# Low parts of six of eight weight pieces made by TensorE in place of VectorE

### Which function is being tuned?

```python
# attention: q, k, v, a_re, a_im of (4, 8, 768, 48), for every step t
scale = np.minimum(mag, 0.999) / (mag + 1e-06)      # mag = |a|
S = a[t] * S + outer(k[t], v[t])                    # complex decay, per channel
y[t] = q[t] @ real(S)
# first network: (3072, 384) @ (384, 2048), softplus, @ (2048, 384)
h = x @ w_in
g = np.maximum(h, 0.0) + np.log1p(np.exp(-np.abs(h)))
x = g @ w_out
# second network
h = (x @ w1) * (x @ w2) @ w3
out = h @ w_out2
```

### Which lines change?

Two 128x128 matrices are made at the start: `one` has ones on its diagonal, `neg` minus ones (fp32r). For pieces 0 to 5, TensorE adds `one` times the raw piece and `neg` times its high part in the three banks of `ps_2`, and ScalarE copies the sum to the low part. Pieces 6 and 7 keep VectorE's subtraction. The rows of the folded matrix use other PSUM banks, with a wait for their eviction from row 5 on. The load of piece 6 is issued behind the stacked keys of tile 0. The reuse of a raw buffer waits for `raw_rd`, which TensorE counts. Steps of tile 1's preparation on VectorE move ahead of the first masking.

```diff
-        ps_w34 = [ps_2[:, 0, 0:DM], ps_2[:, 1, 0:DM], ps_2[:, 2, 0:DM], ps_p[:, 0, 0:DM], ps_p[:, 1, 0:DM],
-                  ps_ay[:, 1, 0:DM], ps_k[:, 0:DM], ps_ay[:, 0, 0:DM]]
+        ps_w34 = [ps_p[:, 0, 0:DM], ps_p[:, 1, 0:DM], ps_ay[:, 1, 0:DM], ps_k[:, 0:DM], ps_ay[:, 0, 0:DM],
+                  ps_p[:, 0, 0:DM], ps_p[:, 1, 0:DM], ps_ay[:, 1, 0:DM]]
 # SyncE
                 if before:
-                    wait(raw_lo, before[-1] + 1)
+                    wait(raw_rd, before[-1] + 1)
-            for i in range(3, 7):
+            for i in range(3, 6):
                 load_piece(i)
             wait(prep_p, 2)
             load_a(1)
@@
                 stack_k(0, c)
+            load_piece(6)
             load_qk(1)
@@
-            wait(raw_lo, 5)
+            wait(raw_rd, BY_PE)
 # ScalarE
+            def raw_low_out(i):
+                eng.wait_ge(raw_rd, i + 1)
+                to = piece_to[i][1] if i < 4 else piece_to[i][1].rearrange("p a n -> p (a n)")
+                src = ps_2[:, :, :] if i < 4 else ps_2[:, :, :].rearrange("p b n -> p (b n)")
+                act(to, src, ACT.Copy).then_inc(raw_lo, 1)
@@
+            eng.wait_ge(diag_in, 1)
+            act(neg[:, :], one[:, :], ACT.Copy, scale=-1.0).then_inc(neg_in, 1)
             prep_squares(0)
             raw_high(0)
             prep_log(0)
             prep_rsqrt(0, first=True)
             raw_high(1)
+            raw_low_out(0)
+            raw_low_out(1)
             raw_high(2)
+            for mi in range(4):
+                w34_rows(mi)
             raw_high(3)
             prep_psquares(0)
+            w34_rows(4)
+            raw_low_out(2)
             prep_inverse(0)
+            w34_rows(5)
             prep_squares(1)
             prep_log(1)
             prep_rsqrt(1)
-            for mi in range(NM2):
+            for mi in range(6, NM2):
                 w34_rows(mi)
             for i in range(4, 7):
                 raw_high(i)
+                if i <= BY_PE:
+                    raw_low_out(i - 1)
             k_by_tokens(0, 0)
 # VectorE
-            prep(0, True, ["m2"])
-            raw_low(0)
-            prep(0, True, ["newton", "scale start", "scale"] + steps("a", 0, 1) + steps("run", 1, 2))
-            raw_low(1)
-            prep(0, True, steps("run", 3, 4, 5, 6, 7))
-            raw_low(2)
-            prep(0, True, ["ends"] + steps("carry", 1, 2, 4))
-            raw_low(3)
-            prep(0, True, steps("carry", 8, 16, 32) + by + [...], first=True)
+            prep(0, True, ["m2", "newton", "scale start", "scale"] + steps("a", 0, 1) + steps("run", 1, 2, 3, 4, 5, 6, 7) +
+                 ["ends"] + steps("carry", 1, 2, 4, 8, 16, 32) + by + [...], first=True)
             prep(1, False, ["m2", "newton", "scale start", "scale"] + steps("a", 0, 1))
-            for i in range(4, 7):
-                prep(1, False, steps("run", i - 3))
-                raw_low(i)
-            prep(1, False, steps("run", 4))
+            prep(1, False, steps("run", 1, 2, 3, 4, 5, 6, 7))
+            raw_low(6)
+            prep(1, False, ["ends"] + steps("carry", 1))
             mask_scores(0, 0)
-            between = [steps("run", 5), steps("run", 6), steps("run", 7), ["ends"] + steps("carry", 1),
-                       steps("carry", 2, 4), steps("carry", 8, 16), steps("carry", 32) + by[:1], by[1:3], by[3:], [], ["p"], []]
+            between = [steps("carry", 2), steps("carry", 4), steps("carry", 8), steps("carry", 16), steps("carry", 32),
+                       by[:1], by[1:2], by[2:3], by[3:], [], ["p"], []]
 # TensorE
-            for mi in range(NM2):
+            def piece_low(i):
+                eng.wait_ge(raw_hi, i + 1)
+                if i:
+                    eng.wait_ge(raw_lo, i)
+                for b in range(3):
+                    bs = slice(512 * b, 512 * b + 512)
+                    high = win_h[:, b, 512 * i:512 * i + 512] if i < 4 else \
+                        wo_h[:, 4 * (i - 4):4 * (i - 3), :].rearrange("p a n -> p (a n)")[:, bs]
+                    mm(ps_2[:, b, :], one[:, :], raw[RAW[i]][:, bs], start=True, stop=False)
+                    last = mm(ps_2[:, b, :], neg[:, :], high, start=False, stop=True)
+                last.then_inc(raw_rd, 1)
+
+            def w34_row(mi):
                 if mi % 4 == 0:
                     eng.wait_ge(w3_ld[mi // 4], 32 if mi == 0 else 16)
+                if mi >= 5:
+                    eng.wait_ge(w34_ev, mi - 4)
                 for c in range(NM2):
                     last = mm(ps_w34[mi], w3s[:, c, P * mi:P * (mi + 1)], wo2s[:, c, :], start=c == 0, stop=c == NM2 - 1)
                 last.then_inc(w34_mm, 1)
+
+            for i in range(2):
+                piece_low(i)
+            for mi in range(NM2):
+                w34_row(mi)
+                if mi == 4:
+                    piece_low(2)
+            for i in range(3, BY_PE):
+                piece_low(i)
```

More of the change, by code:

```diff
@@ L85, in build @@
         an, at_att = sb("an", [P, 2, GT])
+        at_an = at_att
         qk, _ = sb("qk", [P, 2, GT])
@@ L106, in build @@
         RAW = [0, 1, 0, 1, 2, 0, 1, 0]
+        BY_PE = 6
+        one, _ = sb("one", [P, P], at=at_sp + 12 * PIECE)
+        neg, _ = sb("neg", [P, P], F32R, at=at_sp + 12 * PIECE + 4 * P)
+        assert at_sp + 12 * PIECE + 8 * P <= at_an
         w34s, _ = sb("w34s", [P, NM2, DM], at=at_g)
@@ L170, in build @@
         raw_lo = sem("raw_lo")
+        raw_rd = sem("raw_rd")
+        diag_in = sem("diag_in")
+        neg_in = sem("neg_in")
         w3_ld = [sem("w3_ld0"), sem("w3_ld1")]
@@ L638, in _ @@
             nc.gpsimd.iota(row_t[:, 0:1], pattern=[[0, 1]], base=0, channel_multiplier=1).then_inc(mask_in, 1)
+            nc.gpsimd.memset(one[:, :], 0.0)
+            eng.drain()
+            nc.gpsimd.affine_select(out=one[:, :], in_=one[:, :], compare_op=ALU.not_equal, fill=1.0, base=0,
+                                    pattern=[[-1, P]], channel_multiplier=1).then_inc(diag_in, 1)
             nc.gpsimd.memset(ident[:, :], 0.0)
@@ L1155, in _ @@
             tokens_mask()
-            prep(0, True, ["m2"])
-            raw_low(0)
-            prep(0, True, ["newton", "scale start", "scale"] + steps("a", 0, 1) + steps("run", 1, 2))
-            raw_low(1)
-            prep(0, True, steps("run", 3, 4, 5, 6, 7))
-            raw_low(2)
-            prep(0, True, ["ends"] + steps("carry", 1, 2, 4))
-            raw_low(3)
-            prep(0, True, steps("carry", 8, 16, 32) + by + ["p", ("q", 0), ("q", 1), "p2", "inverse", "keys", "keys end"], first=True)
+            prep(0, True, ["m2", "newton", "scale start", "scale"] + steps("a", 0, 1) + steps("run", 1, 2, 3, 4, 5, 6, 7) +
+                 ["ends"] + steps("carry", 1, 2, 4, 8, 16, 32) + by + ["p", ("q", 0), ("q", 1), "p2", "inverse", "keys", "keys end"], first=True)
             prep(1, False, ["m2", "newton", "scale start", "scale"] + steps("a", 0, 1))
-            for i in range(4, 7):
-                prep(1, False, steps("run", i - 3))
-                raw_low(i)
-            prep(1, False, steps("run", 4))
+            prep(1, False, steps("run", 1, 2, 3, 4, 5, 6, 7))
+            raw_low(6)
+            prep(1, False, ["ends"] + steps("carry", 1))
             mask_scores(0, 0)
-            between = [steps("run", 5), steps("run", 6), steps("run", 7), ["ends"] + steps("carry", 1),
-                       steps("carry", 2, 4), steps("carry", 8, 16), steps("carry", 32) + by[:1], by[1:3], by[3:], [], ["p"], []]
+            between = [steps("carry", 2), steps("carry", 4), steps("carry", 8), steps("carry", 16), steps("carry", 32),
+                       by[:1], by[1:2], by[2:3], by[3:], [], ["p"], []]
             for i in range(NG):
@@ L1332, in _ @@
                 last.then_inc(w34_mm, 1)
+            eng.wait_ge(diag_in, 1)
+            eng.wait_ge(neg_in, 1)
+            for i in range(2):
[6 more added lines that the diff above has]
+                piece_low(i)
             eng.wait_ge(consts, 1)
```

### What did one profiled run look like?

The page is one execution under the profiler, slowest core; times in us unless marked ns, Lnnn a source line. Parts: engine busy times, 40 slices in busy tenths (PEclk is TensorE's granted clock), DMA queues, the critical chain, the costliest instruction groups (busy, mean ns, idle before and its releaser), DMA issues.

```text
span 985.6 us, 14230 instructions
## 1 busy us (share of the span) xinstructions
PE 900.9 (91%) x5298; PEld 802.6 (81%) x5298; DVE 608.7 (62%) x982; ACT 426.5 (43%) x612; POOL 70.1 (7%) x56
## 2 busy tenths in 40 slices
PE   0973838999999999999999999999999999999998
PEld 0543738989989989989889999999888888888887
DVE  5978878989988998898999833355221212121211
ACT  4142263575574584674665654588112120202011
POOL 0000000000000000000000000000222222222221
PEclk9995668999999999999999999999999999999999
DMA  9666066174263382480570460320101010101000
GB/s 336 242 192 192 20 178 149 27 213 123 99 167 97 107 191 67 130 207 26 151 199 13 115 143 13 131 105 26 56 0 65 1 65 1 64 0 64 0 33 32
DMA packets 97877, 99.49 MB, mean 101 GB/s; under 512 B 6928, under 2 KB 88848, under 8 KB 97808
## 3 DMA queue, kind: packets, MB, share of 16 engines
q1 hardware_dynamic: 97808, 98.59, 34.8%
HBM read 63.96 MB, written 29.88 MB: 95 GB/s over the span
## 4 chain that ended last, share of the span: by engine, by line
PE 62%; DVE 22%; ACT 6%; DVEq 5%; issue 3%; DMA 1%; ACTq 1%; SPq 0%
PE ps L1318 7%; PE ps L1320 7%; PE ps L1319 7%; PE ps_p L1318 7%; PE ps_p L1320 7%; PE ps_p L1319 7%; PE ps_ay L1354 3%; DVE sp L1196 2%; DVE an L1022 2%; PE ps_ay L1320 2%; PE ps_ay L1319 2%; PE ps_ay L1318 2%; PE ps_k L1320 2%; PE ps_k L1319 2%; PE ps_k L1318 2%
## 5 line engine op out<-in xcount | busy, mean ns | idle before, releaser
L1318 PE MATMUL ps<-g_h,wo_h 128*128 128x384 f32 x384 | 133.3, 347 | 2.0 <-DVE g_l L1203 2.0
L649 POOL TENSOR_TENSOR abl<-ab,abh 128x512 fp32r<-128x512 f32 x48 | 69.2, 1442 | 908.6 <-DVE abh L1301 908.6
L1320 PE MATMUL ps<-g_h,wo_l 128*128 128x384 f32 x384 | 129.6, 338 | 0.0
L1319 PE MATMUL ps<-g_l,wo_h 128*128 128x384 f32 x384 | 129.3, 337 | 0.0
L1318 PE MATMUL ps_p<-x1h,win_h 128*128 128x384 f32 x336 | 116.8, 348 | 6.1 <-DVE sp L1196 6.1
L1320 PE MATMUL ps_p<-x1h,win_l 128*128 128x384 f32 x336 | 112.7, 335 | 0.0
L1319 PE MATMUL ps_p<-x1l,win_h 128*128 128x384 f32 x336 | 112.5, 335 | 0.0
L1354 PE MATMUL ps_ay<-stq,stk 96*128 96x128 f32 x384 | 56.9, 296 | 39.6 <-DVE am L1145 15.4
L1354 PEld LDWEIGHTS ps_ay<-stq,stk 96*128 96x128 f32 x384 | 53.8, 208 | 41.8 <-issue 26.0
L1292 DVE TENSOR_TENSOR ab<-ps_ay,bc 128x512 f32<-128x512 f32 x24 | 16.6, 692 | 114.6 <-ACT bc L918 114.6
L765 ACT ACTIVATE g_h<-sp 128x768 fp32r<-128x768 f32 (+1 forms) x71 | 55.4, 780 | 65.9 <-DVE sp L1196 65.5
(11 more groups left out here) (160 smaller groups left out, 1993.6 us busy)
## 6 DMA issues: line engine op xcount, KB each, us to landing
qk_scr<-tt SPq DMA_DIRECT2D x16, 576.0 KB, 5.1
stq<-qk_scr SPq DMA_DIRECT2D x48, 192.0 KB, 4.8
qk_scr<-pp SPq DMA_DIRECT2D x16, 576.0 KB, 4.0
stk<-qk_scr SPq DMA_DIRECT2D x48, 192.0 KB, 4.5
an<-in_a_re SPq DMA_DIRECT2D x8, 576.0 KB, 3.9
an<-in_a_im SPq DMA_DIRECT2D x8, 576.0 KB, 5.3
qk<-in_q SPq DMA_DIRECT2D x8, 576.0 KB, 7.6
qk<-in_k SPq DMA_DIRECT2D x8, 576.0 KB, 8.9
```

Of the source, the lines that this page charges most:

```text
L649: tensor_tensor(abl[:, m % AR, :], ab[:, m % 2, :], abh[:, m % AR, :].bitcast(F32), ALU.subtract).then_inc(ab_lo, 1)
L1318: mm(o, wh, xh, start=start, stop=False)
L1319: mm(o, wh, xl, start=False, stop=False)
L1320: return mm(o, wl, xh, start=False, stop=stop)
```

### How long did it take before?

| | before |
|---|---|
| median of 3 runs | 986.51 us (985.63 to 987.29) |
| the profiled execution | 987.42 us, span 985.6 us |
| TensorE busy | 900.9 us (91%) |
| VectorE busy | 608.7 us (62%) |
| ScalarE busy | 426.5 us (43%) |
| from 0 to 200 us: TensorE, VectorE, ScalarE busy | 131.0, 160.5, 75.4 us |
| granted TensorE clock, 70:80, 80:100, 100:110, 140:160 us | 0.60, 0.50, 0.69, 0.57 |

### What was expected?

VectorE was taken to bound the kernel until about 140 us, TensorE behind that. About 5 us gained (4.4, perhaps 1 more from the clock) gave 986.5 - 5 = 981.5 us, range 976.5 to 986.

### Faster or slower?

Change in run time: -0.57%.

| | before | after |
|---|---|---|
| median of 5 runs | 986.94 us (985.63 to 987.29) | 981.64 us (978.47 to 982.79) |
| the profiled execution | 987.42 us, span 985.6 us | 982.79 us, span 981.0 us |
| TensorE, VectorE, ScalarE busy | 900.9, 608.7, 426.5 us | 920.0, 599.0, 436.1 us |
| from 0 to 200 us: TensorE, VectorE, ScalarE busy | 131.0, 160.5, 75.4 us | 153.9, 154.2, 88.6 us |

The ratio is 0.9943, with a 95% interval of 0.9924 to 0.9962: faster by 5.3 us.

A forecast was written before the change was run, and what follows sets the result against it.

The forecast's parts named there:

- Three subtractions leave the preparation of tile 0, and the inverse starts near 54.5 instead of 58.2 us: Tile 0's preparation: 5.3 us of subtractions leave VectorE, ScalarE takes piece 2 out of PSUM first; inverse 3.7 us earlier.
- A piece's six matmuls: TensorE, piece 2 ahead of the inverse: about 2 us, by 0.33 us for 384 columns.
- Row 4 of the folded matrix: TensorE's weight product ahead of piece 2's matmuls: its row 4 ends near 51 us.
- The forecast of 12 us of added work for TensorE: Head of the kernel: TensorE's added 12 us or so fall into its idle time.
- The first masking comes as before, near 91.4 us: Start of tile 1: two more subtractions go, but added VectorE steps stand ahead; 91.4 us, against 91.6 before.
- Behind it, 4.4 us are gained until TensorE binds, and perhaps 1 more from the clock: Behind the first masking: VectorE's work between scores falls 6.9 us, TensorE binds after 4.4; perhaps 1 more if clock stays.
- What is gained in tile 0's attention goes to the end: Behind about 140 us TensorE sets the pace, so what the head gains or loses goes to the end.
- The other side: piece 6 comes late and holds back ScalarE and the first attention: Piece 6 loads behind the stacked keys; first attention 6 us later, 988.5 us; slower by over 0.2% had 0.09.

### Why was the prediction right, and which of its steps missed?

The forecast was 981.5 us, and 981.64 was measured. The main cause is the one forecast. In the first 120 us the chain of waits runs mostly through VectorE, six of its eight subtractions of 1.76 us were taken off it, and TensorE passes the shift on to the end. TensorE's clock takes a share in the gain that was not foreseen. Three measurements show the cause:

- The change also rearranged VectorE's steps and a load. This rearrangement by itself, with all low parts left on VectorE, took 989.18 us against 986.17, slower by 3.0 us; with the subtractions moved as well it took 981.64 against 986.94, faster by 5.3. So moving 10.6 us of subtractions, with the new orders of TensorE and ScalarE and with what the clock did along with it, is worth 3.0 + 5.3 = 8.3 us.
- Two kernels were compared in which needless matmuls kept TensorE at full clock from 80 to 110 us: the kernel after, and the same with two subtractions (3.5 us) given back to VectorE. With them given back, the first low part that GpSimd makes in the second network, a mark of how far TensorE has come, came 3.3 us later, at 687.28 instead of 684.00 us. The total times, 980.70 and 980.99 us, don't show it, since TensorE paused for 3.1 us behind that event in the kernel that was ahead.
- When more needless matmuls made TensorE 15.5 us late in tile 0's attention, that event came 16.2 us later.

That the clock alone did it is not borne out by the two profiled executions. Tile 0's attention on TensorE, from its second scores on, took 32.1 us before, with 4.4 us of waiting and 27.7 of work. After it took 29.1, with 0.65 us of waiting and 28.5 of work. So the waits for VectorE are what went, and the clock there cost 0.8 us more. It gave 1.3 us back in tile 1, as told below. But the clock is a lever of its own. The kernel before with nothing but 16 needless matmuls around its first scores took 983.27 us against 986.83, 3.6 us faster.

The steps, one by one:

- *Three subtractions leave the preparation of tile 0, and the inverse starts near 54.5 instead of 58.2 us.* It started at 54.57, and the recurrence of tile 1 at 77.0 instead of 80.6 us. Two errors inside cancel, which is luck. A piece's six matmuls were put at 2 us and took 3.26 (from 49.76 to 53.02 us): the three fp32 ones go as two instructions of 0.43 us each, the fp32r ones take 0.23. The forecast took 0.33 us for a matmul of 384 columns from a row with 16 instructions, and these are eight matmuls. Row 4 of the folded matrix ended at 49.8 and not at 51 us. The forecast of 12 us of added work for TensorE was low for the same reason: six pieces are 19.6 us. The Trainium skill, FP8 and Floating Point Precision, TensorE Precision Notes, says that true fp32 takes four passes through the array. The trace roughly agrees, with 0.86 us for 512 columns in fp32 and 0.23 in fp32r at full clock, 3.7 times as much.
- *The first masking comes as before, near 91.4 us.* It came at 91.45, 0.2 us earlier than before.
- *Behind it, 4.4 us are gained until TensorE binds, and perhaps 1 more from the clock.* This missed in size, and for the clock in sign. Tile 0's attention on TensorE ended 3.2 us earlier, at 121.32 instead of 124.48. TensorE did bind: it worked without a pause from 92.2 to 118.8 us. But it did so at half clock until 117 us, where the kernel before had full clock from 106 us until it waited. The missing 1.2 us are 0.8 for the longer half clock and 0.65 for a new wait for ScalarE, less 0.2 for the earlier start. With 36 needless matmuls ahead of the second scores, and so at full clock, the attention ended at 113.86 instead of 121.32 us: 7.5 us lie in the half clock.
- *What is gained in tile 0's attention goes to the end.* First 0.8 us were lost: the softplus network began 2.3 us earlier, not 3.2, as the chain now runs through seven issues of SyncE that store the outputs, 4.5 us, and a transfer of 2.0. Half a microsecond came back at the load of tile 1's values (3.9 us for 4.4), then 1.3 us on TensorE. Behind the first scores of tile 1 eighteen matmuls took 3.9 us and not 5.2, as the clock rose after three of them and not after twelve. Another half microsecond was gained between 164 and 694 us. None of these terms was in the forecast: 4.4 - 1.2 - 0.8 + 0.5 + 1.3 + 0.5 make the 4.7 us found at GpSimd's first low part, so that they about cancel.
- *The other side: piece 6 comes late and holds back ScalarE and the first attention.* ScalarE did wait 7.0 us for it, until 85.6 us, and made the copy of the keys at 88.3. The first masking came only at 91.5, so nothing hung on it. ScalarE's high part of piece 6 was ready at 87.0, and VectorE came to its subtraction at 87.7.

So the time was right to 0.1 us partly by luck. That the work taken off VectorE pays until TensorE binds, and that the shift is passed on, was sound. The 3.7 us of the inverse came out by two errors that cancel, and the clock took 0.8 us in tile 0 and gave 1.3 us in tile 1. The executions show how large the clock's share can be. With two subtractions given back and the clock left alone, the span was 979.8 us where the mean granted clock was 0.974 and 988.4 where it was 0.960; at 0.974 it was no longer than that of the kernel after (981.0 and 979.9). In the four traces of kernels without filling, TensorE's clock rose about 9, 14, 20 and 25 us after its second scores began, in stretches where it worked nearly without a pause.

What stays open: kernels with 32 or 36 needless fp32r matmuls ahead of the second scores were 5.4 and 8.4 us ahead of the kernel after at GpSimd's first low part and came in at 980.99 and 980.36 us. TensorE paused for 3.1 and 4.3 us at the start of the second network, with nothing in the trace that released it, and in the second of them ran 4 us more at half clock. Three programs of 14413 to 14421 instructions paused, at one and the same place of TensorE's list, counted from its start; seven others of 14230 to 14503 didn't, whether they came there sooner or later. The Trainium skill, Runtime: NRT & Kernel Launch, Instruction fetch mechanics, says that a taken branch whose target isn't in the loaded pages waits for a fetch. The pause stands three to seven matmuls behind a branch of this kernel, but no run here shows a fetch as its cause.

### What carries over to other kernels?

Where one engine's list sets the pace of a stretch, work moved off it counts about one for one (3.3 us for 3.5 here) up to the first point where another engine binds; behind that, count at the speed that the other engine then has. For TensorE that speed is its clock: read in the trace whether the stretch ran at half clock and when the clock rose, and give the forecast the spread of that moment. Count an fp32 matmul as nearly four fp32r ones (0.86 for 0.23 us), and look at the number of instructions that the profile lists for a matmul before pricing it.

### What did the runs show of the hardware?

- TensorE's granted clock fell to 1.2 GHz in the 8.8 us without work ahead of the second scores (0.84 from 80 to 90 us, 0.50 from 90 to 100). It stayed there through 25 us of back-to-back matmuls before it rose to 2.4 GHz at 117 us. In an execution of the kernel with two subtractions given back it rose after 9 us. The Trainium skill, TensorE: Matmul & The Clock Gate, Loop structure matters more than you think, says that a long wait between matmuls lets the clock drop and dense work keeps it up. The traces agree: with the gap filled the clock was 1.00 from 80 to 110 us, where it is 0.50 from 90 us on without the filling.
- An fp32 matmul of 512 columns goes as two instructions of 0.43 us at full clock; an fp32r one takes 0.23 us with its neighbours. Eighteen of the first took 15.6 us, 36 of the second 8.4.
- ScalarE copies 128x1536 from PSUM to fp32r in 1.45 us, as fast as from SBUF (1.47 to 1.49 us), and in less than VectorE's subtraction of 1.76 us.
- With 64 or 72 instructions more in one place TensorE paused up to 4.3 us at another, 600 us later, and of a gain of 8.4 us ahead of it little was left in the total time. An event ahead of that place, such as GpSimd's first low part, shows what the total time doesn't.
